# A second product by Strassen's seven products, and a reciprocal moved from VectorE to ScalarE

### Which function is being tuned?

```python
# attention: 2 batches, 8 heads, 768 tokens, 64 per head; then both MLPs in turn
x = attn_out.transpose(0, 2, 1, 3).reshape(1536, 512)

# first MLP: w_in 512 x 2048, w_out 2048 x 512, alpha 2048
h = x @ w_in
g = np.maximum(h, 0.0) + alpha * np.minimum(h, 0.0)
x = g @ w_out

# second MLP: weights of the same sizes, a has 4 numbers, b has 2
h = x @ w_in
P = a[0] + a[1] * h + a[2] * h**2 + a[3] * h**3
Q = 1.0 + np.abs(b[0]) * np.abs(h) + np.abs(b[1]) * h**2
out = (P / (Q + 1e-06)) @ w_out
```

### Which lines change?

In the first MLP the second product takes two blocks of hidden rows at a time. The pair of weight blocks (256 x 512) and the pair of g blocks (256 x 512 tokens) are each taken as two by two blocks of 128 rows by 256 columns. VectorE makes the sums and differences of these (`w_sums`, `g_sum_one`, `g_differences`, `g_sums`), ScalarE and VectorE or GpSimd split each combination in its high and low part, and TensorE makes Strassen's seven products. Each has two weight blocks of 128 columns and three matmuls of 256 columns for each, so a pair takes 42 matmuls of 256 columns, where it took 24 of 512. The seven products have a PSUM bank each for a whole tile, which leaves one bank for h (the second block of all has another); after the last pair of a tile the seven are combined into the next layer's input (`start_sums`, `combine`). The sums for the weights are made again in every tile. ScalarE now does the leaky rectifier's two halves, VectorE its sum.

In the second MLP ScalarE makes exp(-ln(Q + eps)), and VectorE makes one Newton step of it with two operations (`newton`) in place of the reciprocal. VectorE stores the rows of the output, which ScalarE did. The last 11 of its 16 output weight blocks are split by VectorE during the first tile (`late_split`). The functions that load weights follow the new layout; they and the declarations are left out here.

```diff
--- before.py
+++ after.py
...
@@ -101,12 +121,12 @@
         qT_ps, kT_ps, s_even_ps, s_odd_ps, kv_even_ps, y_ps, kv_odd_ps = banks[:7]
         kv_ps = (kv_even_ps, kv_odd_ps)
         acc_ps = banks[:4]
-        h_ps = banks[6:8]
+        h_ps = (banks[7], banks[6])
         babs = banks[4]
         den = banks[5]
-        g_ps = banks[4:6]
+        PRODUCTS = ((3, 0, 0), (2, 1, 6), (4, 2, 4), (0, 4, 5), (1, 3, 1), (5, 5, 2), (6, 6, 3))
+        m2_ps, m5_ps, m1_ps, m3_ps, m4_ps, m6_ps, m7_ps = (banks[b_] for _, _, b_ in PRODUCTS)
...
+            def w_raw_hi(p):
+                act.wait_ge(wo_loaded, 32 * p + 32)
+                if p > 1:
+                    act.wait_ge(m_done, 7 * (p - 1))
+                nc.scalar.activation(wc[p % 2][:, 0, 0:2, :], raw_w[:, 0:4:3, :], ACT.Copy
+                                     ).then_inc(wc_hi_ready, 1)
+            def w_sums_hi(p):
+                for i, (first, last, at) in enumerate(((0, 2, 2), (2, 3, 4), (3, 5, 5))):
+                    act.wait_ge(wsum_made, 3 * p + i + 1)
+                    nc.scalar.activation(wc[p % 2][:, 0, at:at + last - first, :], wsum[:, first:last, :],
+                                         ACT.Copy).then_inc(wc_hi_ready, 1)
             evac_T(0, 0)
...
+            def rectify(n):
+                act.wait_ge(h1_done, n + 1)
+                if n >= 2:
+                    act.wait_ge(g1_made, n - 1)
+                if n >= 4:
+                    act.wait_ge(gc_lo_ready, 4 * (n // 2 - 1))
+                ps, q_ = l1_bank(n)[:, :], 2 * (n % 2)
+                nc.scalar.activation(below[:, n % 2, :], ps, ACT.Relu, scale=-1.0)
+                nc.scalar.activation(gbuf[:, n // 2 % 2, q_:q_ + 2, :].rearrange("p h c -> p (h c)"), ps, ACT.Relu
+                                     ).then_inc(h1_read, 1)
+            def gc_hi(p):
+                before = 7 * (p - 1)
+                if p > 0:
+                    act.wait_ge(m_done, before + 2)
+                act.wait_ge(g1_made, 2 * p + 2)
+                nc.scalar.activation(gc[:, 0, 0:2, :], gbuf[:, p % 2, 0:4:3, :], ACT.Copy
+                                     ).then_inc(gc_hi_ready, 1)
+                for i, (first, last, used) in enumerate(((0, 1, 3), (1, 3, 5), (3, 5, 7))):
+                    act.wait_ge(gsum_made, 3 * p + i + 1)
+                    if p > 0:
+                        act.wait_ge(m_done, before + used)
+                    nc.scalar.activation(gc[:, 0, 2 + first:2 + last, :], gsum[:, first:last, :], ACT.Copy
+                                         ).then_inc(gc_hi_ready, 1)
+            def start_sums(t, first, last):
+                parts = ((x2_part(t, 0, 1), m3_ps), (x2_part(t, 0, 0), m1_ps),
+                         (x2_part(t, 1, 1), m1_ps), (x2_part(t, 1, 0), m2_ps))
+                act.wait_ge(h1_done, NF * (t + 1))
+                act.wait_ge(m_done, 7 * NP * t + 7 * (NP - 1) + 4)
+                for dst, ps in parts[first:last]:
+                    nc.scalar.activation(dst, mb(ps), ACT.Copy).then_inc(copied, 1)
+            def x2_hi(t, m):
+                act.wait_ge(combined, 8 * (t + 1))
+                cols = slice(t * TT, (t + 1) * TT)
+                nc.scalar.activation(x_hi[:, m, cols], x_sum[:, m, cols], ACT.Copy
+                                     ).then_inc(x_hi_ready, 1)
+            def g_round(n, f):
+                act.wait_ge(g_made, n + 1)
+                if not isinstance(n, int) or n > 1:
+                    act.wait_ge(g_free, n - 1)
+                nc.scalar.activation(g_hi[:, f % 2, :], g[:, :], ACT.Copy).then_inc(g_hi_ready, 1)
+            rectify(0)
+            rectify(1)
+            for p in range(GP):
+                gc_hi(p)
+                if p + 1 < GP:
+                    w_raw_hi(p + 1)
+                    rectify(2 * p + 2)
+                    w_sums_hi(p + 1)
+                    if p > NP and p % NP in (1, 2):
+                        for m in range(2):
+                            x2_hi(p // NP - 1, 2 * (p % NP) - 2 + m)
+                    if p % NP == NP - 1:
+                        start_sums(p // NP, 0, 4)
+                    rectify(2 * p + 3)
...
+            def h_parts(n, f, x2_block=None):
+                ps = h_ps[f % 2][:, :]
+                first = isinstance(n, int) and n == 0
+                act.wait_ge(h_done, n + 1)
+                if first:
+                    act.wait_ge(gc_lo_ready, 4 * GP)
+                    act.wait_ge(wc_lo_ready, 4 * GP)
                 else:
-                    act.wait_ge(h_read, n + 1)
-                act.wait_ge(g_free, n + 1)
...
-                    act.wait_ge(p_half, n - STEPS1)
+                    act.wait_ge(q_made, n)
+                    act.wait_ge(p_half, n)
                 nc.scalar.activation(hsq[:, :], ps, ACT.Square)
                 nc.scalar.activation(upper[:, f % 2, :], ps, ACT.Identity, scale=a_sb[:, 3:4],
                                      bias=a_sb[:, 2:3]).then_inc(upper_made, 1)
-                nc.scalar.activation(babs[:, :], ps, ACT.Abs, scale=b_sb[:, 0:1]
+                if isinstance(n, int) and n == 1:
+                    act.wait_ge(copied, 4 * TILES)
+                nc.scalar.activation(staged[:, 0, :] if first else babs[:, :], ps, ACT.Abs, scale=b_sb[:, 0:1]
                                      ).then_inc(babs_made, 1)
-                act.wait_ge(babs_made, n - STEPS1 + 1)
-                nc.scalar.activation(babs[:, :], babs[:, :], ACT.Identity, bias=one_eps[:, 0:1]
-                                     ).then_inc(hw_ready, 1)
-                if tile is not None:
-                    x2_hi(tile)
-                g_round(n - 1, f - 1, g_ps[(f - 1) % 2] if first else g)
+                if not first:
+                    g_round(n - 1, f - 1)
                 nc.scalar.activation(num[:, f % 2, :], ps, ACT.Identity, scale=a_sb[:, 1:2],
                                      bias=a_sb[:, 0:1]).then_inc(h_read, 1)
-            def store_rows(t):
-                act.wait_ge(rows_free, t + 1)
-                act.wait_ge(g_free, 2 + STEPS1 + NF * t + NF)
-                for m in range(MB):
-                    nc.scalar.activation(staged[:, m, :], acc_ps[m][:, :], ACT.Copy
-                                         ).then_inc(acc_free, 1)
+                if first:
+                    start_sums(TILES - 1, 0, 2)
+                act.wait_ge(q_made, n + 1)
+                nc.scalar.activation(guess[:, :], staged[:, 1, :] if first else den[:, :], ACT.Ln, bias=one_eps[:, 0:1]
+                                     ).then_inc(logged, 1)
+                act.wait_ge(logged, n + 1)
+                nc.scalar.activation(guess[:, :], guess[:, :], ACT.Exp, scale=-1.0
+                                     ).then_inc(guessed, 1)
+                if first:
+                    start_sums(TILES - 1, 2, 4)
+                if x2_block is not None:
+                    x2_hi(TILES - 1, x2_block)
...
+            def w_sums(p):
+                dve.wait_ge(wo_loaded, 32 * p + 32)
+                if p > 0:
+                    dve.wait_ge(wc_lo_ready, 4 * p)
+                nc.vector.tensor_tensor(wsum[:, 0:2, :], raw_w[:, 0:2, :], raw_w[:, 2:4, :], ALU.add
+                                        ).then_inc(wsum_made, 1)
+                nc.vector.tensor_tensor(wsum[:, 2, :], raw_w[:, 0, :], raw_w[:, 3, :], ALU.add
+                                        ).then_inc(wsum_made, 1)
+                nc.vector.tensor_tensor(wsum[:, 3:5, :], raw_w[:, 1:4:2, :], raw_w[:, 0:4:2, :], ALU.subtract
+                                        ).then_inc(wsum_made, 1)
             nc.vector.memset(one_eps[:, :], 1.0 + 1e-6).then_inc(one_made, 1)
...
+            def leaky(n):
+                q_ = 2 * (n % 2)
+                half = gbuf[:, n // 2 % 2, q_:q_ + 2, :].rearrange("p h c -> p (h c)")
+                dve.wait_ge(h1_read, n + 1)
+                nc.vector.scalar_tensor_tensor(out=half, in0=below[:, n % 2, :],
+                                               scalar=alpha_sb[:, n % NF:n % NF + 1], in1=half,
+                                               op0=ALU.mult, op1=ALU.add).then_inc(g1_made, 1)
+            def g_sum_one(p):
+                dve.wait_ge(g1_made, 2 * p + 2)
+                nc.vector.tensor_tensor(gsum[:, 0, :], gbuf[:, p % 2, 0, :], gbuf[:, p % 2, 3, :], ALU.add
+                                        ).then_inc(gsum_made, 1)
+            def g_differences(p):
+                nc.vector.tensor_tensor(gsum[:, 1:3, :], gbuf[:, p % 2, 0:2, :], gbuf[:, p % 2, 2:4, :],
+                                        ALU.subtract).then_inc(gsum_made, 1)
+            def g_sums(p):
+                nc.vector.tensor_tensor(gsum[:, 3:5, :], gbuf[:, p % 2, 0:4:2, :], gbuf[:, p % 2, 1:4:2, :],
+                                        ALU.add).then_inc(gsum_made, 1)
+            def gc_lo(p, i):
+                first, last = ((0, 2), (2, 3), (3, 5), (5, 7))[i]
```

(238 more changed lines are left out.)

308 lines of the change are left out of this document (138 added, 170 removed).

### What does the profiler show before the change?

One profiled execution on the slowest core, in us unless ns is written; L12 is line 12 of the kernel. 1 busy time (PEld: TensorE's weight loads), 2 busy tenths in 40 slices (PEclk: granted clock), 3 DMA queues, 4 the chain that ended last, 5 costly groups with the idle time before them and its releaser, 6 DMA issues.

```text
span 587.1 us, 8827 instructions
## 1 busy us (share of the span) xinstructions
PE 579.0 (99%) x3047; PEld 483.4 (82%) x3047; DVE 382.4 (65%) x373; ACT 250.5 (43%) x419; POOL 328.3 (56%) x281
## 2 busy tenths in 40 slices
PE   7999999999999999999999999999999999999997
PEld 6898888888888888888888888888888888888886
DVE  5776533434543343543443999989899888898985
ACT  3554111011211011201103777776776676777664
POOL 0042999950000000088887789987767767767673
PEclk9999999999999999999999999999999999999999
DMA  9996333330000000023332000000100000100001
GB/s 184 224 231 158 103 97 107 107 89 1 0 0 0 0 0 0 1 75 104 92 104 89 20 18 1 0 2 1 72 0 0 0 0 0 73 0 2 2 0 71
DMA packets 63482, 29.73 MB, mean 51 GB/s; under 512 B 41312, under 2 KB 57952, under 8 KB 63456
## 3 DMA queue, kind: packets, MB, share of 16 engines
q1 hardware_dynamic: 50832, 26.24, 17.2%
q10 hardware_dynamic: 12624, 3.15, 2.7%
HBM read 26.24 MB, written 3.15 MB: 50 GB/s over the span
## 4 chain that ended last, share of the span: by engine, by line
PE 98%; DMA 1%; ACT 0%; DVE 0%; issue 0%; SPq 0%; DVEq 0%
PE bank L795 44%; PE bank L745 15%; PE bank L748 15%; PE bank L749 15%; PE bank L728 2%; PE bank L694 2%; PE bank L683 2%; PE bank L720 2%; DMA raw_q<-in_q 1%; PE bank L708 1%; PE bank L814 1%; DVE x_lo L448 0%; DVE qs L425 0%; ACT x_hi L290 0%; ACT kT L286 0%
## 5 line engine op out<-in xcount | busy, mean ns | idle before, releaser
L537 DVE RECIPROCAL bank<-bank 128x512 f32<-128x512 f32 x47 | 158.2, 3366 | 1.6
L619 POOL TENSOR_TENSOR w_low<-staged,zero 128x512 f32 x40 | 41.7, 1042 | 171.9 <-PE bank L795 127.2
L331 ACT ACTIVATE g_hi<-bank 128x512 fp32r<-128x512 f32 x48 | 28.8, 599 | 218.7 <-PE bank L795 215.6
L745 PE MATMUL bank<-x_hi,w_low 128*128 (+1 forms) x240 | 93.7, 390 | 0.3 <-DVE x_lo L448 0.3
L749 PE MATMUL bank<-x_hi,w_low 128*128 (+1 forms) x240 | 93.4, 389 | 0.0
L748 PE MATMUL bank<-x_lo,w_low 128*128 (+1 forms) x240 | 93.4, 389 | 0.0
L486 DVE TENSOR_TENSOR g_lo<-bank,g_hi 128x512 fp32r<-128x512 f32 x48 | 33.2, 692 | 89.2 <-ACT g_hi L331 89.2
L654 POOL TENSOR_TENSOR g_lo<-g,g_hi 128x512 fp32r<-128x512 f32 x47 | 60.8, 1293 | 35.4 <-ACT g_hi L331 35.4
L795 PE MATMUL bank<-g_hi,w_low 128*128 128x512 f32 x240 | 78.7, 389 | 0.0
L642 POOL TENSOR_TENSOR upper<-upper,hsq 128x512 f32<-128x512 f32 x48 | 62.2, 1295 | 29.5 <-ACT upper L363 29.2
L795 PE MATMUL bank<-w_low,g_hi 128*128 128x512 f32 x240 | 73.8, 389 | 0.0
(11 more groups left out here) (82 smaller groups left out, 1016.4 us busy)
## 6 DMA issues: line engine op xcount, KB each, us to landing
staged<-in_moe_w_in SPq DMA_DIRECT2D x32, 256.0 KB, 2.6
staged<-in_moe_w_out SPq DMA_DIRECT2D x32, 256.0 KB, 2.6
raw_k<-in_k ACTq DMA_DIRECT2D x12, 256.0 KB, 4.6
raw_q<-in_q SPq DMA_DIRECT2D x12, 256.0 KB, 5.7
vt<-in_v SPq DMA_DIRECT2D x12, 256.0 KB, 5.9
out<-staged SPq DMA_DIRECT2D x11, 256.0 KB, 2.1
out<-staged SPq DMA_DIRECT2D x2, 128.0 KB, 2.0
token_decay<-in_decay SPq DMA_DIRECT2D x1, 8.0 KB, 1.7
```

Source lines behind the costliest of these rows:

```text
L537: nc.vector.reciprocal(den[:, :], den[:, :]).then_inc(dve_t, 1)
L619: pool.tensor_tensor(hi, src, zero[:, :].unsqueeze(1).to_broadcast([P, 1, HB]), ALU.add).then_inc(w_hi_made, 1)
L745: mm = nc.tensor.matmul(ps, hi, xh, start=kc == 0, stop=False)
```

### How fast was the old version?

| | |
|---|---|
| median of three runs | 588.36 us |
| profiled execution, its time | 588.79 us |
| profiled execution, its span | 587.1 us |
| PE busy, of the span | 579.0 us (99%), 3047 matmuls |
| PEld busy | 483.4 us (82%) |
| DVE busy | 382.4 us (65%) |
| ACT busy | 250.5 us (43%) |
| POOL busy | 328.3 us (56%) |
| granted TensorE clock | at the full level (2.4 GHz) in all 40 slices |
| chain that ended last | PE 98%, DMA 1% |

### What was predicted before the run?

TensorE was taken to bound both MLPs. 12 us gained by the seven products, against 8 of 13 us of new waits, made 4 us less: 584 us, between 573 and 600.

### What happened to the run time?

Run time went up by 15.5%.

| | before | after |
|---|---|---|
| median | 588.60 us (4 runs) | 679.26 us (4 runs) |
| ratio, 95% interval | | 1.1547, 1.1524 to 1.1569 |
| span of the profiled execution | 587.1 us | 677.1 us |
| attention, to the first matmul of the first MLP | 58.6 us | 58.5 us |
| first MLP | 263.5 us | 333.0 us |

The change makes the kernel 15% slower. One of the four executions before took 980.82 us, a slow one; the ratio goes by the other three, whose median is 588.36 us. The last two rows are cut at the end of the last second product of the first MLP (330.3 us before, 394.2 us after); the blocks of h that TensorE has made ahead by then, three before and one after, are counted with the second MLP at 2.72 us each. So 69.5 us come in the first MLP and 20.6 us in the second.

What follows compares the result with a forecast made beforehand.

Steps and rivals of the forecast that it cites:

- strongest way to the slower side: Seven products: weight load not hidden behind 256 columns, 0.15 us a matmul, about 617 us; slower by over 2% had 0.13.
- VectorE gets about 7 us of operations a pair, which fits: First MLP: VectorE's 0.7 us operations, about 7 us in all, fit in a pair of 10.3 us.
- ScalarE's 6.6 us a pair: First MLP: ScalarE gets about 6.6 us of 0.6 us operations per pair of 10.3 us, which fits.
- The price of the seven products: First MLP: 42 matmuls of 256 columns at 0.115 to 0.12 us, 4.83 to 5.04 us a pair against 5.44 us.
- The reciprocal brings nothing: Second MLP: the 3.37 us reciprocal leaving VectorE was beside the chain, so removing it gains nothing.
- Late splits: Second MLP's first tile: VectorE's splits lengthen the loop from about 4.9 to 5.8 us against 5.44; about 3 us in all.
- The first pair: First MLP's first pair: g's chain has no head start, costing about 2 us.
- Tile ends: First MLP, two tile ends: four copies and the combining precede the next rectifier, one bank for h; some 3 us each.
- Passage to the second MLP: Going from the first to the second MLP: a new wait of about 2 us.
- a list of waits: Tile ends, first pair, passage and late splits: 13 us of new waits, 8 counted because slack hides some.

Runs made afterwards that it cites:

- the loop of operations alone: No kernel: ten rounds of eight VectorE operations, with or without five GpSimd operations; two SBUF operands took 5.77 us a round alone, 10.55 us beside GpSimd.

### Why was the prediction wrong?

The forecast was 584 us, within 2% of before; measured were 679.26 us, 15% more. Its strongest way to the slower side, 0.15 us for a matmul of 256 columns, wasn't what happened either: unhindered it took 0.120 us.

The main cause is that VectorE and GpSimd hold each other up at SBUF. An operation of VectorE that reads two operands from SBUF takes 0.69 us for 512 columns alone and up to 1.78 us when GpSimd has an operation open. The change gives VectorE twelve operations with two SBUF operands a pair and GpSimd up to eight operations beside them. With GpSimd's work made cheap in two of the three tiles and all of VectorE's kept, the kernel took 626.07 us instead of 679.26; in a pair of the third tile VectorE was busy 6.9 us instead of 11.2, and the pair took 10.5 us instead of 14.0 to 17.3. With all work kept and the low parts of the weight combinations moved from GpSimd to VectorE, a pair with four GpSimd operations took 11.77 us, VectorE busy in 11.74 of them, and one with none 10.52 us, VectorE busy in 9.05.

The Trainium skill has this under "Who interferes with whom" of "SBUF — State Buffer": a VectorE instruction with two SBUF inputs contends with a GpSimd instruction that reads SBUF, and one with at most one SBUF input, outside its two-port modes, does not. By that rule all the sums of this change contend and none of VectorE's operations in the first MLP before did; the traces agree, with 10.67 us for eight operations with two SBUF operands and 5.77 us for eight with one in PSUM, beside the same GpSimd work.

A second cause adds to it in the third tile. Beside the run with nearly all but the matmuls and ScalarE's work cheap (590.10 us) the first MLP lost 19 us in its first tile, 15 in its second and 42 in its third; these 76 us are the 69.5 us lost against before and the 7.0 us that the seven products saved there. In the third tile VectorE was as busy as in the first, 11.2 us a pair, but the pairs grew from 13.8 to as much as 17.3 us, about 15 us in all. The trace shows why: the load of the next pair's output weights went out 5 us after its buffer was free, behind a load that waited for GpSimd's split, and the other engines waited for it. The forecast has no term for it, and no run changed the order of the loads alone. The runs that made GpSimd's work cheap or moved it removed these waits together with the contention, so their gains count both.

Point by point:

- "VectorE gets about 7 us of operations a pair, which fits": this is the step that failed. VectorE's own work was sized right, 6.9 us a pair without GpSimd beside it. That it would fit was not: the price of 0.7 us was read from operations whose other operand lay in PSUM, and the hold-up by GpSimd's work in the same pair was put at nothing. Measured were 11.2 us of VectorE in a pair of 13.8 us. With the low parts of the weight combinations taken from GpSimd and given to VectorE, the kernel took 635.11 us, 44 us less, with more work on the engine that looked full. With ScalarE's rectifier put ahead of its roundings of the weight sums the pair stayed at 13.87 us, with VectorE busy 12.7 us of it. ScalarE's 6.6 us a pair were right (6.5).
- The price of the seven products, 4.83 to 5.04 us a pair: right at the upper end, 5.04 us. Unhindered pairs took 10.52 us against 10.88, which is 8.6 us in all, where 12 were put into the sum.
- "The reciprocal brings nothing": right. Put into the kernel before by itself, the new form gave 590.27 us against 588.68.
- Late splits, 3 us: mis-sized. Made cheap they gave back 10 us; each stands between a quotient and the next denominator, and its subtraction, with both operands in SBUF, took 0.69 us in six of the eleven blocks and 1.64 to 1.67 us in the five where a GpSimd operation was already open.
- The first pair, 2 us: TensorE waited 1.0 us there for g's low parts, with nearly all later work cheap.
- Tile ends, 3 us each: not there once VectorE's work is short; the 10.52 us went on across them.
- Passage to the second MLP, 2 us: mis-sized. With nearly everything but the matmuls cheap the second MLP still took 7.9 us longer than before. That, and the 10 us of late splits, make up 18 of its 20.6 us; the other 2.6 us were not taken apart.

The forecast's balance was thin from the start: 12 us gained against a list of waits. With all sums, splits and low parts nearly free the kernel took 590.10 us, so no mending of the contention alone would have made it faster than before.

What is argued and not shown: that the two engines' shared access was full in a pair of the first tile. Their operations' durations add up to more than the pair, and the changed order of ScalarE speaks for it, since the pair stayed as long and VectorE's operations grew. The order of the loads wasn't tested alone either. The granted clock accounts for little: its mean was 0.990 after the change, which is under 7 us of 677. It fell in the third tile, to 0.66 between 295 and 300 us, after TensorE had been busy for 3.0 us of the 5 before; executions with a mean of 0.979 to 0.982 took 0.2 to 1.4 us longer.

### What carries over to other kernels?

Take the price of a VectorE operation from a row whose operands lie in the same memories, and look at what GpSimd does in the same microseconds: with two SBUF operands an operation beside a busy GpSimd took up to 1.1 us more, with one in PSUM nothing. Where loads share one queue, look which of them is issued behind one that waits for an engine. Fewer but smaller matmuls have to be priced with their overhead and weight loads (an eighth fewer columns gave 7% of the product's time here) and against the slack of the engines that prepare their operands. Before tuning such a trick, run it once with everything but the bounding engine's work made cheap; here that said "no gain".

### What did the hardware show that was not expected?

- A VectorE operation of 256 columns beside GpSimd took 1.52 us against 0.41 alone, and one of 512 columns 1.78 against 0.68: what is added is about 1.1 us each time, near the length of GpSimd's operation (1.27 us), not a share of its own. In the loop of operations alone it was 0.95 and 0.97 us, and only 0.29 us beside a GpSimd operation with one SBUF operand (0.98 us against 0.69).
- The one that begins first is held up least. In the second MLP GpSimd began at 447.44 us and took 1.47 us, and VectorE's subtraction, begun at 447.80, took 1.66 us; at 456.03 us VectorE began first and took 0.69 us, and GpSimd's operation, begun 0.11 us later, took 1.71 us.
- GpSimd's operation grew too when VectorE used two SBUF operands: five subtractions took 8.52 us, against 7.05 us with VectorE idle and 7.23 us with VectorE reading one operand from PSUM.
- A plain float32 copy by VectorE from SBUF to SBUF, 0.43 us alone, took 1.32 to 1.39 us beside GpSimd, and from PSUM 0.69 us: beside a busy GpSimd the source that is slower alone was the faster one.
